# Attention scores as 128-row matmuls of 256 columns, on a k stored with zeros for the other head

### What does this kernel compute?

```python
def _attn_ref(q, k, v):                       # q, k, v: (4, 8, 576, 64) float32
    scores = scale * np.matmul(q, k.transpose(0, 1, 3, 2))
    rel = pos[:, None] - pos[None, :]
    mask_plain = (rel >= 0) & (rel < 32)                          # heads 0 to 3
    mask_dil = (rel >= 0) & (rel < 32 * 4) & (rel % 4 == 0)       # heads 4 to 7
    masks = np.stack([mask_plain if h < H // 2 else mask_dil for h in range(H)], axis=0)
    scores = np.where(masks[None, :, :, :], scores, -1000000000.0)
    scores = scores - np.max(scores, axis=-1, keepdims=True)
    attn = np.exp(scores)
    attn = attn / (np.sum(attn, axis=-1, keepdims=True) + 1e-09)
    return np.matmul(attn, v)
def reference(...):
    x = attention, heads side by side          # (4, 576, 512)
    x = _moe_ref(x, w_gate, w_local, w1, w2)   # routed by argmax of x @ w_gate, 512 -> 1024 -> 512
    return _moe2_ref(x, w_val, conv_w, w_out)  # sigmoid(conv(x)) * (x @ w_val) @ w_out
```

### What was edited?

k gets one buffer for all batches instead of two, in which each head has a plane of its own: a pair's plane 0 holds head 0 on partitions 0 to 63 and zeros on 64 to 127, plane 1 the reverse. VectorE writes the zeros once, ahead of the first load of k. One matmul with 128 rows then takes a block of queries of both heads against both planes, 256 columns; a step has two such matmuls instead of four of 64 rows and 128 columns. The order of the units in a step follows. The scores have PSUM banks 0 and 1, the transposed probabilities 2 and 3. Loads of k and q wait for the scores of the batch before, and SyncE issues them at other places. Ahead of everything TensorE runs 17 bfloat16 matmuls of 512 columns on a tile of zeros.

```diff
-        kT = hole("kT", [128, 2, PAIRS, WINDOW + SEQ], F32)
+        kT = hole("kT", [128, PAIRS, 2, WINDOW + SEQ], F32)
+        warm = rest("warm", [128, 512], BF16)
...
             def load_pair(b, n, q_too=True):
-                if b >= 2:
-                    sp.wait_ge(scores_done, STEPS * (b - 2) + PAIR_STEPS * (n + 1))
+                if b >= 1:
+                    sp.wait_ge(scores_done, STEPS * (b - 1) + PAIR_STEPS * (n + 1))
                 if q_too:
                     sp.dma_start(qT[:, b % 2, n, :], q_t[b, n]).then_inc(qk_loaded[b % 2][n], 16)
-                sp.dma_start(kT[:, b % 2, n, :], k_t[b, n]).then_inc(qk_loaded[b % 2][n], 16)
+                if b == 0:
+                    sp.wait_ge(zeros_ready, PAIRS)
+                for hh in range(2):
+                    rows = slice(hh * HD, (hh + 1) * HD)
+                    sp.dma_start(kT[rows, n, hh, :], k_t[b, n][rows]).then_inc(qk_loaded[b % 2][n], 16)
...
-            for n in range(PAIRS):
-                load_pair(1, n)
+            load_pair(1, 0)
+            load_pair(1, 1)
             load_v(1)
             for b in range(BATCH):
                 store_dil(b)
+                if b + 1 < BATCH:
+                    load_pair(b + 1, 2)
...
                 store_plain(b)
+                if b + 1 < BATCH:
+                    load_pair(b + 1, 3)
                 if b + 2 < BATCH:
-                    for n in range(PAIRS):
-                        load_pair(b + 2, n)
+                    load_pair(b + 2, 0)
+                    load_pair(b + 2, 1)
                     load_v(b + 2)
...
@@ mask_and_max (VectorE)
-                        in0=bank[0:QB, 2 * (j % 2) + u // PW, (u % PW) * KB:(u % PW + 1) * KB],
+                        in0=bank[0:QB, j % 2, u * KB:(u + 1) * KB],
...
+            d.memset(warm[:], 0.0).then_inc(warm_ready, 1)
+            for n in range(PAIRS):
+                d.memset(kT[:, n], 0.0).then_inc(zeros_ready, 1)
             dve.wait_ge(consts_ready, 1)
...
@@ copy_probs (ScalarE)
-                a.copy(probsT[:, j % 2, :], bank[:, 2 * (j % 2), 0:UNITS * QB]).then_inc(probs_copied, 1)
+                a.copy(probsT[:, j % 2, :], bank[:, 2 + j % 2, 0:UNITS * QB]).then_inc(probs_copied, 1)
...
@@ TensorE
             def scores(j):
                 b, n, i = place_of(j)
                 if i == 0:
-                    pe.wait_ge(qk_loaded[b % 2][n], 32 * (b // 2 + 1))
+                    pe.wait_ge(qk_loaded[b % 2][n], 48 * (b // 2 + 1))
+                if j >= 2:
+                    pe.wait_ge(shifted_done, UNITS * (j - 1))
+                for w in range(PW):
+                    t = PW * i + w
+                    ins = mm(bank[0:QB, j % 2, w * 2 * KB:(w + 1) * 2 * KB], qT[:, b % 2, n, t * QB:(t + 1) * QB],
+                             kT[:, n, :, t * QB:t * QB + KB], start=True, stop=True)
+                ins.then_inc(scores_done, 1)
+
+            def transpose_probs(j):
                 if j >= 2:
                     pe.wait_ge(probs_copied, j - 1)
-                for w in range(PW):
-                    t = PW * i + w
-                    for hh in range(2):
-                        rows = slice(hh * HD, (hh + 1) * HD)
-                        ins = mm(bank[0:QB, 2 * (j % 2) + hh, w * KB:(w + 1) * KB],
-                                 qT[rows, b % 2, n, t * QB:(t + 1) * QB],
-                                 kT[rows, b % 2, n, t * QB:t * QB + KB], start=True, stop=True)
-                ins.then_inc(scores_done, 1)
-
-            def transpose_probs(j):
                 for u in range(UNITS):
-                    pe.wait_ge(exp_done, UNITS * j + max(u + 1, PW))
-                    ins = tr(bank[:, 2 * (j % 2), u * QB:(u + 1) * QB], probs[:, j % 2, u, :], ident[0:QB, 0:QB])
+                    pe.wait_ge(exp_done, UNITS * j + u + 1)
+                    ins = tr(bank[:, 2 + j % 2, u * QB:(u + 1) * QB], probs[:, j % 2, u, :], ident[0:QB, 0:QB])
                 ins.then_inc(probs_transposed, 1)
...
+            pe.wait_ge(warm_ready, 1)
+            keep_clock(warm, 17, 7)
             pe.wait_ge(consts_ready, 1)
```

More of the change, by code:

```diff
@@ L233, in build @@
         settled = sem("settled")
+        warm_ready = sem("warm_ready")
+        zeros_ready = sem("zeros_ready")
         pool_chain = sem("pool_chain")
@@ L679, in norm @@
                 dst = (x_plain if h < 4 else x_dil)[:, PW * i:PW * (i + 1), (h % 4) * HD:(h % 4 + 2) * HD]
[L680 to L683, removed]
+                d.tensor_tensor(dst.rearrange("p t (h c) -> p t h c", c=HD),
+                                o[:, :, 0:HD].rearrange("p (t h) c -> p t h c", h=2),
+                                rden[:].rearrange("p (t h) -> p t h", h=2).unsqueeze(3)
+                                .broadcast_to([QB, PW, 2, HD]), ALU.mult).then_inc(normed, 1)
             def mask_and_max(j):
@@ L691, in mask_and_max @@
                 for u in range(UNITS):
-                    t = PW * i + u % PW
+                    t = PW * i + u // 2
                     if PAIR_HEAD[n] >= 4:
@@ L1113, in times_v @@
                 for u in range(UNITS):
-                    h = PAIR_HEAD[n] + u // PW
+                    h = PAIR_HEAD[n] + u % 2
                     ins = mm(bank[0:QB, 4 + j % 2, u * OUTC:(u + 1) * OUTC], probsT[:, j % 2, u * QB:(u + 1) * QB],
-                             vwin[:, b % 2, PW * i + u % PW, h, :], start=True, stop=True)
+                             vwin[:, b % 2, PW * i + u // 2, h, :], start=True, stop=True)
                 ins.then_inc(pv_done, 1)
```

### What did one profiled run look like?

One profiled execution on the slowest core, in us unless ns is written; L12 is line 12 of the kernel. 1 busy time (PEld: TensorE's weight loads), 2 busy tenths in 40 slices (PEclk: granted clock), 3 DMA queues, 4 the chain that ended last, 5 costly groups with the idle time before them and its releaser, 6 DMA issues.

```text
span 670.9 us, 10854 instructions
## 1 busy us (share of the span) xinstructions
PE 620.9 (93%) x3425; PEld 538.3 (80%) x3426; DVE 258.9 (39%) x815; ACT 230.9 (34%) x498; POOL 246.8 (37%) x146
## 2 busy tenths in 40 slices
PE   6999999999975689999999999999998478999988
PEld 5999999999974578887888888888887368898966
DVE  3444444444437311212112112112122359998620
ACT  4455445554430021212122212211222257785421
POOL 1000000109000458547255637275954534532120
PEclk9999999999999799999999999999999768999999
DMA  8316207395136399969886787879887331120112
GB/s 338 151 33 221 92 4 273 100 316 163 37 78 195 83 322 330 386 229 352 309 298 228 242 274 267 256 274 354 298 270 250 109 104 38 61 84 32 64 47 79
DMA packets 62244, 128.18 MB, mean 191 GB/s; under 512 B 9152, under 2 KB 17344, under 8 KB 61696
## 3 DMA queue, kind: packets, MB, share of 16 engines
q1 hardware_dynamic: 38304, 68.43, 30.1%
q0 software_dynamic: 17136, 46.93, 22.1%
q10 hardware_dynamic: 6768, 12.36, 5.2%
HBM read 104.28 MB, written 23.41 MB: 190 GB/s over the span
## 4 chain that ended last, share of the span: by engine, by line
PE 76%; DMA 8%; DVE 5%; POOL 4%; issue 4%; ACT 3%; POOLq 0%; another core or an unknown queue 0%; DVEq 0%; ACTq 0%; SPq 0%
PE bank L1076 42%; PE bank L1115 9%; PE bank L1095 8%; PE bank L1103 6%; PE bank L1138 3%; PE bank L1234 3%; POOL w_low L517 2%; PE bank L1127 2%; DMA x_sorted<-gathered 2%; DMA w_high<-in_moe_w 2%; PE bank L1287 2%; DVE gate_acc L880 1%; PE bank L1199 1%; DMA gathered<-x_tokens,token_idx 1%; DMA stage<-in_moe_w 1%
## 5 line engine op out<-in xcount | busy, mean ns | idle before, releaser
L517 POOL TENSOR_TENSOR w_low<-stage,w_high 128x2048 f32 (+1 forms) x32 | 146.7, 4594 | 77.3 <-DMA stage<-in_moe_w 53.7
L924 ACT ACTIVATE probs<-shifted,negmax 96x128 f32<-96x128 f32 x192 | 66.3, 394 | 80.3 <-DVE negmax L697 80.3
L1076 PE MATMUL bank<-w_high,x_high 128*128 x184 | 74.8, 406 | 3.8 <-DVE x_low L830 1.7
L505 POOL DMA_DIRECT2D w_high<-in_moe_w x16 | 14.1, 883 | 171.8 <-DVE x_dil L680 123.8
L1076 PE MATMUL bank<-w_high,h_high 128*128 x184 | 74.6, 405 | 2.3 <-DVE h_low L839 2.3
L1076 PE MATMUL bank<-w_high,h_low 128*128 x184 | 72.7, 395 | 0.0
L1076 PE MATMUL bank<-w_high,x_low 128*128 x184 | 72.5, 394 | 0.0
L1076 PE MATMUL bank<-w_low,h_high 128*128 x184 | 72.4, 394 | 0.0
L1076 PE MATMUL bank<-w_low,x_high 128*128 x184 | 72.2, 392 | 0.0
L1115 PE MATMUL bank<-vwin,probsT 128*96 128x65 f32 x384 | 69.0, 359 | 0.0
L1115 PEld LDWEIGHTS bank<-vwin,probsT 128*96 128x96 f32 x384 | 67.4, 281 | 0.0
(11 more groups left out here) (165 smaller groups left out, 1130.3 us busy)
## 6 DMA issues: line engine op xcount, KB each, us to landing
w_high<-in_moe_w POOLq DMA_DIRECT2D x16, 2048.0 KB, 13.9
stage<-in_moe_w SPq DMA_DIRECT2D x32, 1024.0 KB, 7.1
y_sorted<-y_sb ACTq DMA_DIRECT2D x25, 256.0 KB
vwin<-in_v SPq DMA_DIRECT2D x4, 1560.0 KB, 10.5
x_sorted<-gathered SPq DMA_DIRECT2D x21, 256.0 KB, 16.2
x_in<-x_sorted ACTq DMA_DIRECT2D x21, 256.0 KB, 6.9
kT<-in_k SPq DMA_DIRECT2D x16, 304.0 KB, 6.5
out<-o_sb SPq DMA_DIRECT2D x18, 256.0 KB, 2.0
```

Source lines behind the costliest of these rows:

```text
L517: g.tensor_tensor(low, stage[:, c % 2, :], high.bitcast(F32), ALU.subtract).then_inc(split_done, 1)
L924: a.activation(probs[:, j % 2, u, :], shifted[:, j % 2, u, :], ACT.Exp, bias=negmax[:, j % 2, u:u + 1], scale=-1.0).then_inc(exp_done, 1)
L1076: ins = mm(dst, l, r, start=first and i == 0, stop=last and i == 2)
```

### What were the times without the change?

| what | value |
|---|---|
| median of 3 runs | 674.58 us |
| profiled execution's own time | 672.46 us |
| its span | 670.9 us |
| TensorE (PE) busy | 620.9 us, 93% of the span |
| VectorE (DVE) busy | 258.9 us, 39% |
| ScalarE (ACT) busy | 230.9 us, 34% |
| stretch from 60 to 100 us: PE / DVE / ACT busy | 40.00 / 18.60 / 19.69 us |
| same stretch: granted TensorE clock | 1.00 |
| stretch from 0 to 15 us: PE busy, DMA share | 8.92 us, 0.88 |
| scores, all 384 matmul records: busy, mean of one | 56.0 us, 444 ns |

### What was expected?

The prediction took TensorE to bound the attention at full clock: 674.6 us plus 21 for the scores and 4 for the later start is about 699, of which prefetching may hide a little; it predicted 698 us, range 676 to 707.

### Did it help?

Run time went down by 9.4%.

The changed kernel takes 612.07 us (median; 608.42 to 618.87) against 674.72 us before; the ratio is 0.9062, with a 95% interval of 0.9003 to 0.9122. It is 9% faster where 3.5% slower was forecast. The profiled execution of the changed kernel is its slowest, 618.87 us, so the waits that its trace shows may be longer than those of the median.

The account below looks back on a forecast made before the run.

Parts of the forecast that it names:

- Busy for all 40 us at the full granted clock: Attention from 60 to 100 us: TensorE always busy at full clock and the bound, VectorE and ScalarE busy half of it.
- a 192-column record every 0.32 us: Nearest float32 record with all rows: two take 0.85 us, one 0.527; scaled to 256 columns, 0.43 or about 0.37 us.
- The price of the new scores: Scores of each attention step: four records make 1.5 to 1.7 us instead of 1.10; over 48 steps 21 us more.
- The forecast's own way to a gain: Scores: 0.32 us mostly unhidden load, 256 columns cost 0.21 us, 12 us gained, 4 lost; faster by over 1%: chance 0.09.
- The start: Before the first scores: zeroing 4864 elements per partition takes 5 us, so the first k request goes out 4 us later.
- The burst runs inside that wait and costs nothing: Kernel start: the 17 matmuls fit into TensorE's wait for q and k, 5.1 us before the change, at no cost.

### Why was the prediction wrong?

The main cause: the attention of the kernel before ran with TensorE at 1.2 GHz from end to end, and the changed kernel runs most of it at 2.4 GHz. A step of attention lasts 2.36 us instead of 3.98. The strongest proof is a kernel in which nothing but 17 matmuls whose result nobody reads (and the zeros that they read) was put ahead of step 12 of the old attention: the same instructions took 3.99 us a step before them and 2.22 behind, and the kernel 615.15 us instead of 674.27.

**"Busy for all 40 us at the full granted clock."** This premise of the forecast failed, and the wrong direction follows from it. The page of before shows 1.00 for the attention. But its records have the length that they have where a page shows 0.50: the product with v takes 1.23 us a step in both, and 0.66 at the higher level. The changed kernel with its burst and with its scores put back to 64 rows shows 0.50 beside steps of the same 3.98 us. The 1.00 is what the view shows ahead of the first change of level that the trace has; in the kernel before no window up to 220 us shows anything else, and at the start of the changed kernel it stands beside 512-column matmuls that follow each other after 0.43 us, which is 1.2 GHz. The forecast saw a sign of it, a 192-column record every 0.32 us, and took it for the price of the operation at full speed; in the changed kernel the same two records take the same 0.85 us where the view shows 0.50.

**The price of the new scores.** The forecast said 1.5 to 1.7 us a step instead of 1.1. At 1.2 GHz they take 1.81 (from 121.75 to 123.56), which is 0.71 us more against the 0.4 to 0.6 forecast. The whole step takes 4.55 instead of 3.98, 0.57 more, since its other groups are 0.14 us shorter together. So the term was too small for the scores and about right for the step, at the clock at which its rows were taken. At 2.4 GHz the scores take 0.92 us. With 64 rows they take 0.62 at that level, and the step 2.22: at equal clock the new form is the slower one, by 0.14 us a step, or 0.1 with the short waits of the kernel with the old scores and the burst, as forecast in direction. The forecast's own way to a gain, 667 us, had a record of 256 columns at 0.21 us. At 2.4 GHz one takes 0.23, but because of the clock and not of a hidden weight load, and the groups beside the scores gain by the clock too.

**The start.** The forecast was a first score some 4 us later, for the zeroing of k. It came 5.1 us later (10.24 instead of 5.12): four memsets of 1.07 us put the first request for k at 6.51 us instead of 0.99. The first request for v went out at 9.56 instead of 2.37, and a wait of 2.5 us for v followed. With 64-row scores and all else changed, no burst included, the kernel took 680.43 us: 7 us more than the 673.47 of before.

**"The burst runs inside that wait and costs nothing."** True, and in the changed kernel it also brings nothing: without it the kernel took 610.72 us, with it 612.07. What the forecast lacked was the thought that either part could lift the clock. On the old kernel the burst alone gave 597.7 us. There no wait for data follows it, and the higher level outlasts its waits for ScalarE, 0.81 us at most.

**What lifts and what loses the level.** Six kernels show it together:

| scores | burst | other parts changed | time, us | steady step, us |
|---|---|---|---|---|
| 64 rows | none | no | 674.3 | 3.98 |
| 64 rows | yes | no | 597.7 | 2.22 |
| 128 rows | none | yes | 610.7 | 2.36 |
| 128 rows | yes | yes | 612.1 | 2.36 |
| 64 rows | none | yes | 680.4 | 3.98 |
| 64 rows | yes | yes | 679.5 | 3.98 |

The 64-row scores hold the higher level once TensorE has it and no wait takes it, and never brought it back in some 190 us at the lower one. The 128-row scores bring it back within a few steps: in the changed kernel some 3 us after the fall at 18.8 us, and some 14 us after that at 121.2. In the full change that matters, because the later loads of k and v make TensorE wait 3.1 us from 7.1 us on and 2.5 from 15.0 on. So in this change the 128-row scores are what makes the difference: with them back at 64 rows, the same loads and the same burst, the kernel took 679.45 us instead of 612.07. What is worse at equal clock is what makes the changed kernel fast, though it stays 14 us behind the old kernel with the burst alone.

**The sum.** 48 steps of 1.62 us less are 78 us. Taken off again, in the profiled execution: 5 us of later start, 2.5 of waiting for v, 2.9 of waiting for k near 120 us, and an estimated 8 us for the work at 1.2 GHz after those waits (3.4 and 13.1 us of it). That leaves 59; the attention's last logits came 58 us earlier, at 140.1 instead of 198.3 us. The rest of the kernel, from there to the end, took 477 us instead of 473, so the gain lies in the attention alone.

**What stays open.** The 128-row scores differ from the 64-row ones in the rows that they fill and in how long they keep TensorE streaming (1.81 against 1.10 us of a step at the lower level). Which of the two lifts the clock was not separated; that it isn't the length of one matmul was shown by cutting it into two of 128 columns, 611.58 us. The separate banks went with the 128-row form and were not tried by themselves. They can hardly matter at the lower level, where TensorE had no wait in a step. The 14 us between the burst alone and the full change were read from traces only, and between the profiled executions they are 20 us (598.87 and 618.87). There 0.14 us a step is 7 us, the first score is 2.8 us later (10.24 instead of 7.42), the waits for v and k are 5.4 and the work at the lower level costs some 8; less 3.5 us of small waits that the kernel with the burst alone has, that is about 20. No run took these parts one by one. Which wait costs the level isn't settled either: in the changed kernel the level outlasted one of 3.1 us for k, and behind one of 2.5 us for v it fell 1.4 us after TensorE had resumed work.

### What carries over to other kernels?

Before any price is taken from a row, find the clock at which the row ran, from the distance of records with a known number of columns, and not from the granted clock alone: a steady 1.00 ahead of the first change that the trace shows said nothing here. A stage in which TensorE is busy all the time can be at half speed throughout, as this attention was, and a few microseconds of unused matmuls in front of it may be worth more than any rewriting of its work. After such a burst, look for waits on data: a level that was lost there came back here only where the work itself could lift it.

### What did the runs show of the hardware?

- TensorE can be busy for 40 of 40 us and stay at 1.2 GHz (0.50 in the windows of the kernel with 64-row scores and the burst), with the clock never rising in some 190 us; 17 bfloat16 matmuls of 512 columns, 4.6 us of them, lift it.
- The two levels show in every kind of record: a product of 65 columns takes 0.154 us at the lower and 0.083 at the higher (1.23 and 0.66 for eight), a float32 record of 256 columns 0.45 and 0.23 (1.81 and 0.92 for four).
- Two head matmuls of 64 rows on different halves of the rows beat one of 128 rows over the same outputs: 0.62 us against 0.92 at the higher level, 1.10 against 1.81 at the lower.
- A fall of the clock can lag the wait ahead of it. In the changed kernel TensorE resumed work at 17.45 us, after 2.47 us of waiting for v, and the level fell at 18.8 us with no wait between. With 64-row scores and the burst, the 16 records behind a wait of 3.16 us took 1.12 us, and the level fell at 11.8 us, in the next wait.
- The length of a wait didn't tell here by itself whether the level is lost. In the changed kernel the level outlasted a wait of 3.1 us for k at the start. Without the burst it outlasted one of 1.47 us and was lost just behind one of 1.59 us.
